# First tiles of the dense layer computed half by half, and most of the expert pick made one turn sooner, in a fused attention and mixture-of-experts kernel

**Profile.** The page is one execution under the profiler, slowest core; times in us unless marked ns, Lnnn a source line. Parts: engine busy times, 40 slices in busy tenths (PEclk is TensorE's granted clock), DMA queues, the critical chain, the costliest instruction groups (busy, mean ns, idle before and its releaser), DMA issues.

```text
span 797.4 us, 17084 instructions
## 1 busy us (share of the span) xinstructions
PE 770.9 (97%) x6784; PEld 578.0 (72%) x6784; DVE 624.8 (78%) x1075; ACT 425.1 (53%) x703; POOL 293.3 (37%) x244
## 2 busy tenths in 40 slices
PE   8899999999999999999999999997999999999994
PEld 8888878787878787878787877555565565666662
DVE  8968999999998999998999965867776767766220
ACT  2478759595968595868686779500121221222221
POOL 4424482627272727263636350001221231222311
PEclk9999999999999999999999999995999999999998
DMA  9962256463656464655464365105424415415500
GB/s 308 376 208 65 77 198 235 151 234 143 233 190 212 152 226 160 210 213 197 172 199 185 111 216 191 61 21 189 169 89 152 188 61 189 186 44 208 218 31 30
DMA packets 47791, 133.49 MB, mean 167 GB/s; under 512 B 5344, under 2 KB 19808, under 8 KB 45664
## 3 DMA queue, kind: packets, MB, share of 16 engines
q1 hardware_dynamic: 38880, 93.07, 33.6%
q0 software_dynamic: 5376, 34.61, 11.8%
q10 hardware_dynamic: 3456, 4.72, 1.7%
HBM read 97.78 MB, written 34.60 MB: 166 GB/s over the span
## 4 chain that ended last, share of the span: by engine, by line
PE 82%; DVE 11%; ACT 2%; issue 2%; DMA 2%; POOL 0%; SPq 0%; ACTq 0%; DVEq 0%
PE bank L425 79%; DVE cmp L1285 2%; PE bank L708 1%; DMA stage<-in_moe_w_out 1%; DVE g_lo L1385 1%; ACT t_sb L785 1%; PE bank L450 1%; PE bank L511 1%; DVE inv L987 1%; DMA k_tok<-in_k 1%; DVE t_sb L1364 1%; DVE rdec L1002 0%; DVE t_sb L1357 0%; DVE t_sb L1360 0%; DVE tmp L1275 0%
## 5 line engine op out<-in xcount | busy, mean ns | idle before, releaser
L425 PE MATMUL bank<-x_hi,win_hi 128*128 128x256 f16 x576 | 158.4, 275 | 2.3 <-DVE x_lo L1050 1.4
L425 PE MATMUL bank<-x_lo,win_hi 128*128 128x256 f16 x576 | 158.2, 275 | 0.0
L425 PE MATMUL bank<-x_hi,win_lo 128*128 128x256 f16 x576 | 158.0, 274 | 0.0
L1514 POOL TENSOR_TENSOR g_lo<-t_sb,g_hi 128x512 f16<-128x512 f32 x88 | 122.2, 1421 | 46.7 <-ACT g_hi L785 46.7
L425 PE MATMUL bank<-wout_hi,g_hi 128*128 128x392 f16 (+1 forms) x416 | 129.1, 317 | 0.8 <-issue 0.8
L425 PE MATMUL bank<-wout_lo,g_hi 128*128 128x392 f16 (+1 forms) x416 | 128.8, 316 | 0.0
L425 PE MATMUL bank<-wout_hi,g_lo 128*128 128x392 f16 (+1 forms) x416 | 128.7, 316 | 0.0
L785 ACT ACTIVATE g_lo<-bank 128x384 f16<-128x384 f32 x64 | 31.4, 490 | 143.4 <-PE bank L425 143.4
L1498 POOL TENSOR_TENSOR dv<-v_tok,dot 128x384 f32<-128x384 f32 x24 | 29.8, 1241 | 187.8 <-DVE dot L1017 187.8
L785 ACT ACTIVATE g_hi<-t_sb 128x512 f16<-128x512 f32 x96 | 56.5, 623 | 54.6 <-PE bank L425 54.4
L1066 DVE TENSOR_TENSOR t_sb<-t_sb,h_sb 128x512 f32<-128x512 f32 x96 | 83.0, 912 | 2.0 <-ACT t_sb L785 1.4
(11 more groups left out here) (183 smaller groups left out, 1592.3 us busy)
## 6 DMA issues: line engine op xcount, KB each, us to landing
stage<-in_moe_w SPq DMA_DIRECT2D x22, 768.0 KB, 6.3
w_split<-stage SPq DMA_DIRECT2D x22, 768.0 KB, 4.5
fold_w<-in_moe_w SPq DMA_DIRECT2D x10, 768.0 KB, 9.0
w_split<-fold_w SPq DMA_DIRECT2D x10, 768.0 KB, 7.7
wt<-in_w_turned SPq DMA_DIRECT2D x24, 258.0 KB, 3.3
kt<-in_k_turned SPq DMA_DIRECT2D x24, 256.0 KB, 2.6
rt<-in_r_turned SPq DMA_DIRECT2D x24, 256.0 KB, 2.8
r_tok<-in_r SPq DMA_DIRECT2D x24, 192.0 KB, 6.0
```

What stands on the lines that cost most here:

```text
L425: return nc.tensor.matmul(*a, **k)
L1514: G.tensor_tensor(g_lo[:, j * GW:(j + 1) * GW], t_sb[:, j * GW:(j + 1) * GW], g_hi[:, j * GW:(j + 1) * GW], ALU.subtract).then_inc(s["glo" ...
```

**Old kernel.**

| | before |
|---|---|
| median of three runs | 801.81 us |
| the profiled execution's own time | 799.13 us |
| its span | 797.4 us |
| TensorE busy | 770.9 us (97%) |
| VectorE busy | 624.8 us (78%) |
| ScalarE busy | 425.1 us (53%) |
| granted TensorE clock, mean | 0.98 |
| first product of tile 0 of turn 0 starts | 28.52 us |
| distance of the starts of its products | 0.11 us |

**Computes.**

```python
def _attn_ref(r, k, v, w, u):                  # B, H, S, D = 4, 8, 768, 48
    for t in range(S):
        cur = np.einsum('bhd,bhe->bhde', u[None] * kt, vt)
        y[:, :, t] = np.einsum('bhd,bhde->bhe', rt, state + cur)
        state = wt[:, :, :, None] * state + np.einsum('bhd,bhe->bhde', kt, vt)

def _moe_ref(x, w_in, w_out):                  # 3072 x 384, d_ff = 2048
    h = x @ w_in
    sp = np.where(h > 20.0, h, np.log1p(np.exp(np.minimum(h, 20.0))))
    return (h * np.tanh(sp)) @ w_out

def _moe2_ref(x, w_gate, w1, w2):              # E = 8 experts, F = 1024
    cap = N // E
    logits = x @ w_gate
    order = np.argsort(-logits.flatten())      # greedy by logit, each expert full at cap
    for idx in order:
        tok, e = idx // E, idx % E
        if assigned[tok] >= 0 or counts[e] >= cap:
            continue
        assigned[tok] = e
        counts[e] += 1
    for e in range(E):
        out[assigned == e] = np.maximum(x[assigned == e] @ w1[e], 0.0) @ w2[e]
```

**Change tried.** Of the 24 token tiles the first twenty (`OLD = NT - 2 * CH`) get their maximum, pick and one-hot in slot 8 of the last turn, and their largest magnitude goes to one more column of `L`; behind the last logits only the other four remain. The constants that VectorE made in that slot are made in slot 13 of the turn before. ScalarE's table load of the last turn moves from slot 15 to behind the stage's last stores. At the start the first two tiles are made chunk by chunk: the first chunk's halves take the place of five idle products, and VectorE's remainder of the second weight piece goes ahead of the scan of chunk 2. GpSimd's remainder of the fourth piece now waits for it.

```diff
+            def half_tile(j, c):
+                if j == 0:
+                    if c == 0:
+                        pe.wait_ge(s["whi"], 1)
+                        pe.wait_ge(s["wlo"], 1)
+                        pe.wait_ge(s["att"], 4)
+                    pe.wait_ge(s["xhi"], c + 1)
+                    pe.wait_ge(s["xlo"], c + 1)
+                for f in range(2):
+                    cols, toks = slice((2 * j + f) * P, (2 * j + f + 1) * P), slice(c * P, (c + 1) * P)
+                    ops = [(a[:, k3, cols], b[:, k3, toks]) for k3 in range(KT)
+                           for a, b in ((win_hi, x_hi[0]), (win_hi, x_lo[0]), (win_lo, x_hi[0]))]
+                    for t, (a, b) in enumerate(ops):
+                        last = mm(hb[HB[j]][:, f * TOK + c * P:f * TOK + (c + 1) * P], a, b,
+                                  start=t == 0, stop=t == len(ops) - 1)
+                if c == CH - 1:
+                    last.then_inc(s["h"], 1)
...
-                if slot < NJ:
+                if i == 0 and slot < 2:
+                    half_tile(slot, 1)
+                elif slot < NJ:
                     tile(i, slot, *here)
...
             turn_x(1)
-            warm(ident[:, :], 5)
+            half_tile(0, 0)
+            half_tile(1, 0)
             first_stage(turn, finish)
...
                     if slot == SLOTS - 1:
                         rounded(i, NJ - 1)
-                        if i == NI - 1:
-                            nc.scalar.preload_act_table_set("sigmoid_and_others")
...
             finish(NI - 1, 1)
+            nc.scalar.preload_act_table_set("sigmoid_and_others")
...
+            def pick_expert(js=slice(0, NT), fill_a=None, fill_b=None):
+                n = js.stop - js.start
+                link(V.tensor_reduce(val[:, js], L3[:, js, :], AX.X, ALU.max))
+                if fill_a:
+                    fill_a()
+                link(V.tensor_tensor(less[:, js, :], L3[:, js, :], over_e(val[:, js]), ALU.is_lt))
+                link(V.tensor_tensor(tmp3[:, js, :], less[:, js, :], over_j(eighths[:, :], n), ALU.add))
+                if fill_b:
+                    fill_b()
+                link(V.tensor_reduce(pick[:, js], tmp3[:, js, :], AX.X, ALU.min))
...
                     if slot == 0:
+                        split_piece(1)
                         products(2)
-                        split_piece(1)
...
                 if slot == 8:
                     expert_piece(i, slot)
+                    if i == NI - 1:
+                        dve.wait_ge(s["L"], OLD)
+                        link(V.tensor_reduce(L[:, NT * E:NT * E + 1], L[:, 0:OLD * E], AX.X, ALU.max,
+                                             apply_absolute_value=True))
+                        pick_expert(slice(0, OLD))
+                        one_hot_expert(slice(0, OLD))
...
-                elif i == NI - 1 and slot == 8:
-                    dve.wait_ge(s["const"], 1)
-                    link(V.tensor_scalar(eighths[:, :], iota_e[:, :], 1.0 / E, None, ALU.mult))
...
                 elif slot >= 13:
+                    if i == NI - 2 and slot == 13:
+                        dve.wait_ge(s["const"], 1)
+                        link(V.tensor_scalar(eighths[:, :], iota_e[:, :], 1.0 / E, None, ALU.mult))
...
             dve.wait_ge(s["L"], NT)
-            V.tensor_reduce(amax[:, :], L[:, :], AX.X, ALU.max, apply_absolute_value=True).then_inc(s["maxin"], 1)
-            pick_expert()
-            one_hot_expert()
+            V.tensor_reduce(amax[:, :], L[:, OLD * E:NT * E + 1], AX.X, ALU.max, apply_absolute_value=True
+                            ).then_inc(s["maxin"], 1)
+            pick_expert(slice(OLD, NT))
+            one_hot_expert(slice(OLD, NT))
...
                 kind, q = W_PIECES[n]
                 hi_, lo_, _ = w_parts(kind, q)
                 pool.wait_ge(s["whi"], n + 1)
+                pool.wait_ge(s["wlo"], 2)
                 G.tensor_tensor(lo_, staged(n, kind), hi_, ALU.subtract
                                 ).then_inc(s["winlo"], 1)
```

More of the change, by code:

```diff
@@ L128, in moe_chain @@
         x2s = [sb(f"x2s{c}", [P, DM]) for c in range(CH)]
-        L = sb("L", [P, NT * E])
-        L3 = L[:, :].rearrange("p (j e) -> p j e", e=E)
+        L = sb("L", [P, NT * E + 1])
+        L3 = L[:, 0:NT * E].rearrange("p (j e) -> p j e", e=E)
         val = sb("val", [P, NT])
@@ L1086, in expert_piece, with did, link, over_e @@
                                            ALU.mult, ALU.subtract).then_inc(s["plo"], 1)
+            OLD = NT - 2 * CH
+            chain = [0]
+            def did(ins):
+                chain[0] += 1
+                ins.then_inc(s["rd"], 1)
+                return chain[0]
+            def link(ins):
+                dve.wait_ge(s["rd"], did(ins))
+            def over_e(x):
+                return x.rearrange("p (j o) -> p j o", o=1).to_broadcast([P, x.shape[1], E])
+            def over_j(x, n=NT):
+                return x.rearrange("p (o e) -> p o e", o=1).to_broadcast([P, n, E])
+            def over_t(x, n):
+                return x.rearrange("p (j o) -> p j o", o=1).to_broadcast([P, NT, n])
+            def pick_expert(js=slice(0, NT), fill_a=None, fill_b=None):
[8 more added lines that the diff above has]
+                link(V.tensor_reduce(pick[:, js], tmp3[:, js, :], AX.X, ALU.min))
+            def one_hot_expert(js=slice(0, NT)):
+                hot = V.tensor_tensor(oh[:, js, :], over_j(eighths[:, :], js.stop - js.start), over_e(pick[:, js]),
+                                      ALU.is_equal)
+                if js.stop == NT:
+                    hot.then_inc(s["oh"], 1)
             def turn(i, slot):
@@ L1196, in turn @@
                 elif slot >= 13:
+                    if i == NI - 2 and slot == 13:
+                        dve.wait_ge(s["const"], 1)
+                        link(V.tensor_scalar(eighths[:, :], iota_e[:, :], 1.0 / E, None, ALU.mult))
+                        link(V.tensor_scalar(iota_hi[:, :], iota_hi[:, :], ROUND, None, ALU.add))
+                        link(V.tensor_scalar(part_hi[:, :], part_no[:, :], -(NLO - 1) / 2, ROUND, ALU.add, ALU.add))
+                        link(V.tensor_scalar(part_hi[:, :], part_hi[:, :], ROUND, None, ALU.subtract))
+                        link(V.tensor_scalar(part_lo[:, :], part_no[:, :], part_hi[:, 0:1], None, ALU.subtract))
+                        link(V.tensor_scalar(own_s[:, :], own_s[:, :], part_hi[:, 0:1], None, ALU.is_equal))
+                        link(V.tensor_scalar(own_b[:, :], own_b[:, :], part_hi[:, 0:1], None, ALU.is_equal))
+                        V.tensor_scalar(copies[:, :], cols[:, :], part_lo[:, 0:1], None, ALU.is_equal
+                                        ).then_inc(s["copies"], 1)
+                        link(V.scalar_tensor_tensor(rank_b[:, :], ident[:, :], -MARK, upper[:, :], ALU.mult, ALU.add))
                     if i == NI - 1 and slot == SLOTS - 1:
@@ L1221, in _ @@
                 V.memset(steps[:, t:t + 1], 2.0 * float(NTHR) ** -(t + 1))
[L1222 to L1230, removed]
             did(V.memset(lo[0][:, :], 0.0))
@@ L1259, in _ @@
             first_stage(turn, finish)
[L1261 to L1282, removed]
             def compare(x, limits):
@@ L1436, in _ @@
                 choose(r)
-                pick_expert(lambda: low_h(new, 0), lambda: low_h(new, 1))
+                pick_expert(slice(0, NT), lambda: low_h(new, 0), lambda: low_h(new, 1))
                 if r < E - 2:
```

**Predicted.** It took a weight load behind full DMA engines to bound the first turn, and ScalarE's rounding, table load and copies, then VectorE, the stage's end; 0.2 + 1.3 + 0.6 = 2.1 us off 801.8 gave 799.7 us, range 798.0 to 801.6.

**Effect.** New time over old: 0.9977, so close to no change.

The changed kernel takes 799.78 us (median of 22 runs, 797.75 to 803.15) against 801.91 us (22 runs, 798.78 to 805.31) for the kernel before on the same chips. The ratio is 0.9977, 95% interval 0.9967 to 0.9987: it is faster by 1.85 us, between 1.0 and 2.6.

A forecast was written before the change was run, and what follows sets the result against it.

The forecast's parts named there:

- the start: First turn: remainder ahead of scan issues the weight load at most 1.14 us sooner, full DMA; 0.2 us, bounds 0 and 1.1.
- the table load: End of the stage: ScalarE's load stands in the path; moved behind the last stores, all comes back, 1.3 us.
- the shorter operations: Behind the last logits: six VectorE operations shrink, at most 1.1 us; GpSimd's maximum may become the wait, so 0.6 us.
- the two larger terms: End of the stage: table load moved away, 1.3 us, and VectorE's six shorter operations, 0.6 us.
- The clock as the way to the other side: First turn: TensorE idles longer, low clock lasts longer, costs some 3 us, about 802.8 us; slower by over 0.2% 0.08.

The follow-up runs named there:

- 26 more narrow products: Kernel before with 26 narrow products of unused result added behind the idle products ahead of the second search round; 801.25 us, ratio 0.9993.
- late picks: Changed kernel with all 24 tiles' maximum, pick, one-hot and largest magnitude made behind the last logits again, table load still moved; 800.89 us, ratio 0.9983.

**Why the prediction was right, and where it was not.**

**The main cause.** The kernel is faster because the path from ScalarE's last rounding of the first stage to the first comparison of the expert search became 2.13 us shorter (7.08 us, now 4.95): 1.13 us by the table load moved away, 1.00 us by VectorE's shorter operations. With the changes at the end of the stage alone, and the old start, the kernel took 799.92 us against 801.65 us, and the path was 4.96 us. That is as much as the whole change within the uncertainty of both: the changed kernel's ratio is 0.9977 (0.9967 to 0.9987) and that of the end alone 0.9975 (0.9957 to 0.9993).

The gain in time, 1.85 us, is nearer to what TensorE got back. Before the change it stood still for 0.76 us ahead of its remaining sums and for 0.99 us until the first comparison, 1.75 us together. With the change, and with the end alone, it has no gap from 508 to 516 us, and the chain that ended last runs through TensorE alone from 505 to 527 us. So TensorE is the limit of this stretch now. An even shorter path to the comparison should bring little more there; that was not tried. The clock does not explain the gain: the mean granted clock of a run is 0.976 in the median of the changed kernel's runs, and 0.977 in that of 29 runs of the kernel before.

**How the sum came out.** The prediction added 0.2 us for the start, 1.3 for the table load and 0.6 for the shorter operations to 2.1 us. The runs showed nothing that can be measured, 1.13 and 1.00 us. The mechanisms of the two larger terms were right; that the sum meets the 2.13 us of the path so closely is luck, since two terms were too large and one too small.

**The table load.** The prediction took its 1.28 us as a term of the path that comes back whole, because the last logits' products end early enough. It lay on the path, but 1.13 us came back there: the last pair of the logits' copies now waits 0.81 us for TensorE, whose products did not end early enough. That step missed by 0.15 us. It also left out a second effect. ScalarE's copies free the banks in which TensorE makes its remaining sums (the kernel waits for them, and before the change the first sum starts at 511.16 us, 0.10 us behind the copies' end), so the load held TensorE too: in the four profiles with the load in place TensorE is busy for 3.24 to 3.37 us of the 4 us at 508 to 512 us, in the three without it for 4.00. In three of those four profiles its clock then falls to the lower level, 1.2 GHz, somewhere between 510 and 516 us; in none of the three without the load does it fall there. With the load put back in the changed kernel, the first comparison came 1.14 us later behind the rounding, the second 2.59 us later (10.80 us behind it instead of 8.21), and the kernel took 802.06 us against 801.9 us for the kernel before, all of the gain lost. The difference of the two ratios, 0.9999 and 0.9977, is 1.8 us with an uncertainty of about 1.4 us. So 1.14 us is the part that the distances show surely; the rest fits the lower clock on TensorE's sums in such executions, but was not shown apart from it.

The Trainium skill, "ScalarE: Activation LUTs", section "What ACT_TABLE_LOAD costs", puts the instruction at about 1283 ns and adds a drain of about 1380 ns to every switch. The trace agrees with the first (1.28 us) and not with the second: before the change the next copy started at 510.05 us, 0.01 us behind the load's end, and the measurement decides.

**The shorter operations.** The prediction counted 0.6 us out of at most 1.1, since GpSimd's maximum across partitions might become the wait. It did not: VectorE goes from the last of the six operations to `top`, the first that needs that maximum, without a wait. The six operations take 1.10 us instead of 2.10. With them put back to 24 tiles and the table load still moved away, the path grew by 1.01 us and TensorE waited 0.77 us for the first comparison; that kernel took 800.89 us, between the two, but its time is not told apart from the changed kernel's. The mechanism was right and this term was too small by 0.4 us. An operation of 192 elements takes 0.36 us and one of 32 takes 0.19 us. The Trainium skill, "VectorE: DVE Perf Modes", section "The TRN2 errata — SBUF-src ops pay a fixed extra latency per instruction", gives (N + 151) / 0.96 ns for an fp32 addition of two tensors, by which an estimate for these sizes is 0.357 and 0.191 us. The trace agrees with it for the operations on two tensors, the addition among them (0.36 and 0.19 us). So only the time of the elements is saved.

**The start.** The prediction gave it 0.2 us, for the reason that the chain runs through a weight load that queues in full DMA engines. That held: in the changed kernel the load was issued 0.96 us sooner and landed 0.14 us later, with the DMA share at 1.03. With the start alone the kernel took 802.02 us, ratio 0.9998 (0.9983 to 1.0013), so nothing can be measured of it; 0.2 us is inside what the interval allows.

**The clock as the way to the other side.** The prediction named a longer low clock in the first turn, at a price of some 3 us for which it gave no row. In the profile of the changed kernel the low stretch moved and did not grow. But in two of the four profiles with the new start it lasted twice as long as in the three with the old one (clock lost, as the sum of one minus the granted clock over the stretch: 3.4 us against 1.7). So this part of the mechanism does occur; the price does not. With the start alone the kernel was slower by 1.0 us at most, and the longer stretches did not put the last rounding later than the old start has it. Distance from ScalarE's rounding of the second reloaded piece to the last rounding of the stage, in seven profiles:

| start | granted clock below 1, from 26 to 60 us | us |
|---|---|---|
| old, kernel before | 48 to 52 us | 508.11 - 40.81 = 467.30 |
| old, end alone | 30 to 34 us | 508.15 - 41.68 = 466.47 |
| old, 26 more narrow products | 41 to 45 us | 509.08 - 40.99 = 468.09 |
| new, changed kernel | 37 to 42 us | 507.35 - 40.94 = 466.41 |
| new, start alone | 39 to 44 us | 508.37 - 41.63 = 466.74 |
| new, table load put back | 37 to 45 us | 508.05 - 40.83 = 467.22 |
| new, late picks | 37 to 44 us | 508.20 - 41.00 = 467.20 |

Every profile has a further low stretch, at 63 to 69 us or at 75 to 80 us, the one with the start alone at both. The two kinds overlap, in the distance and in the time of the last rounding (508.11 to 509.08 us with the old start, 507.35 to 508.37 with the new). The 0.76 us by which the changed kernel's rounding came sooner than in the trace of before (507.35 against 508.11) is thus not shown to be a gain of the start: the other three profiles with it have 508.05 us and more.

**Why the two traces show only 0.8 us.** At the first comparison of the expert search the changed kernel's trace is 2.89 us ahead of that of before (512.30 against 515.19). It loses 1.35 us in the fourth step of the second search round (4.20 us between comparisons instead of 2.85). All six profiles of kernels other than the one before have 4.1 to 4.6 us there, with the old start and the new; only the one of the kernel before was spared, and whether its other executions are is not shown. Another 0.6 us goes right behind: the lead is 1.5 us at the last comparison of the round (552.54 against 554.03 us) and 0.9 at the first of the next (563.20 against 564.07). The granted clock is 0.50 up to 560 us in both traces, so the kernel that is early may run more of its products at that clock. This was read from the two traces and not tested. What holds the step back is not shown. A theory that it is the fetch of a block of instructions, shifted by the new start, fell: the step is as long (4.13 us) with the start undone, and no such block moved there.

**What to carry to other kernels.**

A table load is free only where nothing waits for ScalarE: put it behind the last result that another engine needs, and look not only at the consumer of the result but also at the engine whose PSUM banks those copies free. Work on data that is there long before the last of it can be done early, where its engine has room, but what it gives back is the elements and not the fixed part of each operation (here 0.17 of 0.36 us). When a path has become shorter, look which engine is the limit now: here it was TensorE, and 2.13 us of path gave about 1.8 us of time. For differences of a few tenths of a per cent, compare distances between two fixed instructions inside several traces; a single pair of traces showed 0.8 us here, where the medians differ by about twice as much.

**What the runs showed of the hardware that was not expected.**

- The low level of TensorE's clock (1.2 GHz of 2.4) falls at different places of the first turn: with the old start at 30 to 34, 41 to 45 or 48 to 52 us, with the new one at 37 to 42, 39 to 44, 37 to 45 or 37 to 44 us. With the old start the last rounding came 0.9 us later with the low stretch at 41 to 45 us than with the one at 30 to 34 us (509.08 against 508.15 us); these two kernels differ in the end of the stage as well.
- With the table load in place TensorE idled for 0.76 us behind a stretch of narrow products (8 columns each) at 510 to 512 us, and in three of four profiles the low clock followed.
- In the fourth step of the second search round the 24 count products have ended by the records and their reader on VectorE starts 1.2 to 1.9 us behind them in six of seven profiles, 0.1 us in the seventh, while gathered rows land. The reason stays open.
- Some small VectorE operations took far longer in their new place: making `iota_hi` (12 elements) 1.08 us instead of 0.17, and `copies` 1.11 us instead of 0.29, while those on a single element beside them kept their 0.15 us. All four kernels with the moved constants show it. GpSimd ran its 128x512 subtractions there and was idle at the old place; the cause was not tried. The last rounding did not come later for it: its distance is 466.41 to 467.22 us in these four and 466.74 to 468.09 in the other three.
